# Another order for the seven products of the joined third product, and VectorE in place of GpSimd for low parts

### Which function is being tuned?

```python
B, H, S, D = 4, 12, 448, 64
scores = cap * tanh(q @ k.T / sqrt(D) / cap)
x = softmax(scores) @ v                 # heads side by side: 1792 tokens x 768
x = (sigmoid(x @ w_gate) * (x @ w_val)) @ w_out     # 768 -> 1536 -> 768
h = x @ w_in                            # the third product, 768 -> 2048
return (h * cos(h)) @ w_out2            # the fourth product, 2048 -> 768
```

### What was edited?

The groups of a unit are issued as 1, 5, 2, 6, 3, 7, 4 instead of 1, 5, 2, 3, 6, 7, 4, and interleaved with the next unit in another way. ScalarE rounds the first two blocks of the next quad (`round_quad_first`) one unit ahead and the last block (`round_quad_last`) apart from it, with a semaphore of its own that group 4 waits for. The loops of ScalarE and VectorE follow the new order. In the fourth product, the low parts of the weight sums (12 tiles of 128x1024) go from GpSimd's queue to VectorE's.

```diff
-    third_order = [(0, 1), (0, 5)]
-    for unit in range(U3):
-        third_order += [(unit, 2), (unit, 3), (unit, 6), (unit + 1, 1), (unit, 7), (unit + 1, 5), (unit, 4)]
+    third_order = [(0, 1), (0, 5), (0, 2)]
+    for unit in range(U3 - 1):
+        third_order += [(unit, 6), (unit, 3), (unit + 1, 1), (unit, 7), (unit + 1, 5), (unit + 1, 2), (unit, 4)]
+    third_order += [(U3 - 1, 6), (U3 - 1, 3), (U3 - 1, 7), (U3 - 1, 4)]
...
@@ GpSimd @@
-            for m in range(GROUPS4):
-                if is_sum(m):
-                    low_of_sum4(m)
@@ TensorE, third_group @@
                 if i == 4:
+                    e.wait_ge(s_arnd2, j + 1)
                     e.wait_ge(s_c22, j + 1)
@@ ScalarE @@
+            turns(0, "11")
+            round_quad_first(1)
             for j in range(U3):
+                cosine(j, "11")
                 if j > 0:
-                    cosine(j - 1, "22")
                     turns(j - 1, "21")
-                turns(j, "11")
-                if j > 0:
-                    cosine(j - 1, "21")
                 if j == U3 - 1:
                     for k in range(ZK, 2 * ZK):
                         g_operand_high(0, k)
-                cosine(j, "11")
-                if j + 1 < U3:
-                    round_quad(j + 1)
+                if j > 0:
+                    cosine(j - 1, "21")
                 turns(j, "12")
                 if j + 1 < U3:
                     first_copy(j + 1)
...
                 turns(j, "22")
+                if j + 1 < U3:
+                    round_quad_last(j + 1)
+                cosine(j, "22")
+                if j + 1 < U3:
+                    turns(j + 1, "11")
+                if j + 2 < U3:
+                    round_quad_first(j + 2)
@@ VectorE @@
+            def low_of_sum4(m):
+
+                if m < GROUPS4 and is_sum(m):
+                    e.wait_ge(s_rnd4, m + 1)
+                    e.tensor_tensor(lo4(m), lo4_whole(m), f32(hi4(m)), ALU.subtract).then_inc(s_low4, 1)
...
             fifth(0)
+            angles(0, "11")
             for j in range(U3):
                 if j > 0:
                     h21(j - 1)
-                    times_cosine(j - 1, "22")
+                times_cosine(j, "11")
+                if j == U3 - 1:
+                    for k in range(ZK):
+                        g_operand_low(0, k)
+                if j > 0:
                     angles(j - 1, "21")
-                angles(j, "11")
+                sixth(j)
+                h12(j)
                 if j > 0:
                     times_cosine(j - 1, "21")
-                sixth(j)
-                h12(j)
-                if j + 1 < U3:
-                    times_cosine(j, "11")
-                    angles(j, "12")
-                    h22(j)
-                else:
+                angles(j, "12")
+                if j == U3 - 1:
                     for k in range(ZK, 2 * ZK):
                         g_operand_low(0, k)
-                    h22(j)
-                    times_cosine(j, "11")
-                    angles(j, "12")
+                h22(j)
+                times_cosine(j, "12")
+                angles(j, "22")
+                if j + 1 < U3:
+                    fifth(j + 1)
+                else:
                     for k in range(2 * ZK, GK):
                         g_operand_low(0, k)
-                times_cosine(j, "12")
+                times_cosine(j, "22")
                 if j + 1 < U3:
-                    fifth(j + 1)
+                    angles(j + 1, "11")
...
+                    if k in (4, 6, GK + 1):
+                        low_of_sum4(QUADS * (n + 1) + {4: 0, 6: 1, GK + 1: 2}[k])
```

More of the change, by code:

```diff
@@ L111 @@
 FORMS_OUT = ("11", "12", "22", "21")
-FORMS = ("11", "12", "22", "21")
 PADS = 1 + 2 + 1 + 2
@@ L271, in build @@
     s_qlowld = [sem(f"quad_low_loaded{p}") for p in range(LO)]
-    s_sum, s_sumhi, s_sums, s_arnd = sem("quad_summed"), sem("sums_hi_done"), sem("sums_split"), sem("quad_rounded")
+    s_sum, s_sumhi, s_sums, s_arnd = sem("quad_summed"), sem("sums_hi_done"), sem("sums_split"), sem("first_row_rounded")
+    s_arnd2 = sem("last_block_rounded")
     s_zadd, s_zophi, s_zop = sem("z_added"), sem("z_operand_hi_done"), sem("z_operand_split")
@@ L507, in all_heads_done @@
         e.wait_ge(s_o, 2 * (B * PAIRS - ALONE))
-    third_order = [(0, 1), (0, 5)]
-    for unit in range(U3):
-        third_order += [(unit, 2), (unit, 3), (unit, 6), (unit + 1, 1), (unit, 7), (unit + 1, 5), (unit, 4)]
-    third_order = [(unit, i) for unit, i in third_order if unit < U3]
+    third_order = [(0, 1), (0, 5), (0, 2)]
+    for unit in range(U3 - 1):
+        third_order += [(unit, 6), (unit, 3), (unit + 1, 1), (unit, 7), (unit + 1, 5), (unit + 1, 2), (unit, 4)]
+    third_order += [(U3 - 1, 6), (U3 - 1, 3), (U3 - 1, 7), (U3 - 1, 4)]
+    form_order = [(0, "11"), (0, "12"), (0, "22")]
+    for unit in range(1, U3):
+        form_order += [(unit, "11"), (unit - 1, "21"), (unit, "12"), (unit, "22")]
+    form_order += [(U3 - 1, "21")]
     def third_done(j, i):
@@ L569, in form_no @@
     def form_no(j, form):
-        return len(FORMS) * j + FORMS.index(form)
+        return form_order.index((j, form))
     def is_sum(m):
@@ L1067, in sum_quad @@
                     rest(s_lo[j % 2][:, at, :], out[:, at, :], s_hi[j % 2][:, at, :]).then_inc(s_sums, 1)
-            def low_of_sum4(m):
-                e.wait_ge(s_rnd4, m + 1)
-                rest(lo4(m), lo4_whole(m), hi4(m)).then_inc(s_low4, 1)
             for b in range(B):
@@ L1725, in alone, with round_quad_first, round_quad_last @@
                     exp_alone(tiles[1])
-            def round_quad(j):
+            def round_quad_first(j):
                 e.wait_ge(s_sum, 4 * j + 4)
-                whole = quad_whole_of(j)
-                e.activation(quad_of(j)[:, 0:2 * ZK, :], whole[:, 0:2 * ZK, :], ACT.Copy)
-                e.activation(quad_of(j)[:, 3 * ZK:4 * ZK, :], whole[:, 3 * ZK:4 * ZK, :], ACT.Copy).then_inc(s_arnd, 1)
+                e.activation(quad_of(j)[:, 0:2 * ZK, :], quad_whole_of(j)[:, 0:2 * ZK, :], ACT.Copy).then_inc(s_arnd, 1)
+            def round_quad_last(j):
+                e.wait_ge(s_sum, 4 * j + 4)
+                at = slice(3 * ZK, 4 * ZK)
+                e.activation(quad_of(j)[:, at, :], quad_whole_of(j)[:, at, :], ACT.Copy).then_inc(s_arnd2, 1)
             def turns(j, form):
@@ L1809, in _ @@
                     e.activation(warm[:, :], half_pi[:, :], ACT.Sin)
-                    round_quad(0)
+                    round_quad_first(0)
+                    round_quad_last(0)
                 second_product(b)
@@ L1843, in _ @@
                         g_operand_high(0, k)
-            cosine(U3 - 1, "22")
             turns(U3 - 1, "21")
@@ L2319, in _ @@
                     h21(j - 1)
-                    times_cosine(j - 1, "22")
+                times_cosine(j, "11")
[3 more added lines that the diff above has]
+                if j > 0:
                     angles(j - 1, "21")
-                angles(j, "11")
+                sixth(j)
+                h12(j)
                 if j > 0:
                     times_cosine(j - 1, "21")
-                sixth(j)
-                h12(j)
-                if j + 1 < U3:
-                    times_cosine(j, "11")
-                    angles(j, "12")
-                    h22(j)
-                else:
+                angles(j, "12")
+                if j == U3 - 1:
                     for k in range(ZK, 2 * ZK):
                         g_operand_low(0, k)
-                    h22(j)
-                    times_cosine(j, "11")
-                    angles(j, "12")
+                h22(j)
[4 more added lines that the diff above has]
+                else:
                     for k in range(2 * ZK, GK):
                         g_operand_low(0, k)
-                times_cosine(j, "12")
+                times_cosine(j, "22")
                 if j + 1 < U3:
-                    fifth(j + 1)
[L2342 to L2345, removed]
+                    angles(j + 1, "11")
             h21(U3 - 1)
-            times_cosine(U3 - 1, "22")
             angles(U3 - 1, "21")
```

### What did one profiled run look like?

The page is one execution under the profiler, slowest core; times in us unless marked ns, Lnnn a source line. Parts: engine busy times, 40 slices in busy tenths (PEclk is TensorE's granted clock), DMA queues, the critical chain, the costliest instruction groups (busy, mean ns, idle before and its releaser), DMA issues.

```text
span 1273.4 us, 16844 instructions
## 1 busy us (share of the span) xinstructions
PE 1200.5 (94%) x5763; PEld 1077.0 (85%) x5763; DVE 761.7 (60%) x1342; ACT 616.0 (48%) x1143; POOL 693.7 (54%) x574
## 2 busy tenths in 40 slices
PE   8999999999999999999999998879999887786999
PEld 6779998999999899999999887769988776685898
DVE  8941168877653788766423697751223656768682
ACT  8931155576422676666503766651122344447341
POOL 7969968889643366644353466641633344632350
PEclk8999999999999999999999999889999988889999
DMA  5579978787556778787777787667977712114333
GB/s 163 160 255 323 314 254 268 231 248 254 174 204 227 236 253 253 237 267 241 226 255 236 218 239 227 174 189 249 335 288 288 271 50 81 62 60 156 123 130 116
DMA packets 133044, 271.63 MB, mean 213 GB/s; under 512 B 50400, under 2 KB 60384, under 8 KB 132960
## 3 DMA queue, kind: packets, MB, share of 16 engines
q1 hardware_dynamic: 129360, 265.05, 63.6%
q10 hardware_dynamic: 3600, 5.51, 1.2%
HBM read 202.15 MB, written 52.69 MB: 200 GB/s over the span
## 4 chain that ended last, share of the span: by engine, by line
PE 77%; ACT 5%; issue 4%; DVE 4%; DMA 3%; SPq 3%; POOL 3%; ACTq 0%; POOLq 0%; DVEq 0%
PE acc L1218 17%; PE acc L1219 17%; PE acc L1220 17%; PE acc L1367 4%; PE acc L1368 3%; PE acc L1369 3%; PE acc L1170 2%; PE s_ps L1115 2%; PE s_ps L1116 2%; PE s_ps L1367 2%; PE s_ps L1368 2%; PE s_ps L1369 2%; SPq L698 2%; ACT prob L1493 1%; PE t_ps L1190 1%
## 5 line engine op out<-in xcount | busy, mean ns | idle before, releaser
L1218 PE MATMUL acc<-x_hi,w_hi 128*128 128x448 f32 x576 | 212.0, 368 | 0.7 <-DMA w_hi<-w_pair 0.7
L1219 PE MATMUL acc<-x_lo,w_hi 128*128 128x448 f32 x576 | 211.6, 367 | 0.0
L1220 PE MATMUL acc<-x_hi,w_lo 128*128 128x448 f32 x576 | 211.5, 367 | 0.0
L872 POOL TENSOR_TENSOR w_lo<-w_lo_whole,w_hi 128x768 fp32r<-128x768 f32 (+1 forms) x76 | 164.9, 2172 | 76.3 <-ACT w_hi L1779 70.9
L1218 PE MATMUL acc<-h_hi,w_hi 128*128 128x448 f32 x480 | 178.7, 372 | 2.8 <-DMA w_hi<-w_pair 2.8
L1219 PE MATMUL acc<-h_lo,w_hi 128*128 128x448 f32 x480 | 176.8, 368 | 0.0
L1220 PE MATMUL acc<-h_hi,w_lo 128*128 128x448 f32 x480 | 176.5, 368 | 0.0
L872 POOL TENSOR_TENSOR pt_lo<-pt_lo_whole,pt_hi 128x1344 fp32r<-128x1344 f32 x24 | 74.3, 3094 | 138.5 <-ACT pt_hi L1537 138.3
L2052 DVE SCALAR_TENSOR_TENSOR acc<-scratch,acc 128x448 f32<-128x448 f32 x48 | 30.0, 626 | 147.7 <-PE acc L1220 147.6
L1218 PEld LDWEIGHTS acc<-x_hi,w_hi 128*128 128x128 f32 x576 | 108.6, 189 | 10.6 <-DMA w_hi<-w_pair 1.0
L1219 PEld LDWEIGHTS acc<-x_lo,w_hi 128*128 128x128 f32 x576 | 108.6, 189 | 9.6 <-issue 0.2
(11 more groups left out here) (307 smaller groups left out, 2903.2 us busy)
## 6 DMA issues: line engine op xcount, KB each, us to landing
w_lo<-w_pair SPq DMA_DIRECT2D x132, 384.0 KB, 4.4
w_hi<-w_pair SPq DMA_DIRECT2D x108, 384.0 KB, 4.6
w_lo_whole<-w SPq DMA_DIRECT2D x52, 384.0 KB, 3.9
w_pair<-w_lo SPq DMA_DIRECT2D x52, 384.0 KB, 4.5
qk_in_whole<-qk SPq DMA_DIRECT2D x37, 512.0 KB, 5.4
w_pair<-w_hi SPq DMA_DIRECT2D x36, 384.0 KB, 5.0
w_lo<-w_pair SPq DMA_DIRECT2D x21, 512.0 KB, 4.5
w_hi_whole<-w SPq DMA_DIRECT2D x21, 512.0 KB, 4.4
```

The source lines that it names most:

```text
L872: return e.tensor_tensor(out, whole, f32(hi), ALU.subtract)
L1218: e.matmul(out[:, 0:S], w_hi[u % HI][:, wb, :], a_hi[:, kb, :], start=first, stop=False)
L1219: e.matmul(out[:, 0:S], w_hi[u % HI][:, wb, :], a_lo[:, kb, :], start=False, stop=False)
L1220: return e.matmul(out[:, 0:S], w_lo[u % LO][:, wb, :], a_hi[:, kb, :], start=False, stop=last)
```

### How long did it take before?

| What | Value |
|---|---|
| time, median of 3 (lowest, highest) | 1269.2 us (1268.91, 1269.59) |
| profiled execution: its time, its span | 1275.53 us, 1273.4 us |
| TensorE busy over the span | 1200.5 us (94%) |
| VectorE, ScalarE, GpSimd busy over the span | 761.7, 616.0, 693.7 us |
| 1040 to 1060 us (third product, joined): TensorE, VectorE, ScalarE, GpSimd busy, granted clock | 16.61, 13.18, 8.36, 9.94 us, 0.84 |
| 1160 to 1180 us (early in the fourth): the same | 12.07, 15.35, 14.57, 11.34 us, 0.89 |
| 1200 to 1220 us (fourth): the same | 20.00, 19.29, 11.37, 13.11 us, 1.00 |
| starts of neighbouring matmuls, at full granted clock (1049.71 to 1053.64) | 0.207 us apart |
| the same after a long wait (1058.12 to 1062.97) | 0.37 us apart |

### Faster or slower?

New time over old: 0.9671, so faster.

| | before | after |
|---|---|---|
| median (4 runs each, same chip) | 1269.06 us | 1225.09 us (1223.05 to 1235.09) |
| ratio | | 0.9671, 95% interval 0.9618 to 0.9725 |
| profiled execution: time, span | 1275.53, 1273.4 us | 1235.09, 1233.3 us |
| joined third, first matmul to the fourth's first | 148.49 us | 124.30 us |
| joined fourth, from there to the end | 117.35 us | 105.45 us |

The change made the kernel faster by about 44 us, inside the range. The profiled execution of the kernel after was the slowest of its four; a second profile of it is read with the last experiment. The two traces are 40.1 us apart: 24.2 us come from the third and 11.9 us from the fourth. The other 4.0 us are ahead of the joined third, where no instruction was changed: over the eight traces of this study it starts between 1003.1 and 1007.6 us, and in the two of the kernel after 2.6 us apart.

A forecast was written before the change was run, and what follows sets the result against it. The prediction took TensorE to be bound by hand-offs, not its own work. Its terms, 33 us from the third, minus 2 in the last unit, plus 8 from the fourth, gave 39 us: 1230 us, range 1219 to 1244.

The forecast's parts named there:

- less 8 for VectorE: Joined third: VectorE and ScalarE alternating keep a unit above 13.0 us; 1.2 us lost seven times, 8 us.
- A wait costs 5.8 us, seven of them 41 us: Joined third: TensorE's waits of 3.4 to 3.6 us plus 2.3 us of slow matmuls, about 41 us in all.
- the 19.1 us of the forecast: Joined third, kernel before: time from one unit's first group to the next, against 13.0 us for its 63 matmuls.
- Two or three groups between each group and the sum that needs it: Joined third, new order: groups of 1.86 us stand between each group and the sum or copy needing it.
- VectorE and ScalarE become the limit, 14.2 us a unit: Joined third after the change: their alternation, 13.0 us a round plus the slow cosine product, sets 14.2 us a unit.
- Minus 2 us in the last unit: End of the joined third: low parts ahead of the sixth and seventh sums make it tighter, costing 2 us.
- The fourth gives 8 us: Fourth product: the 7.2 us wait on GpSimd's low parts and the slow matmuls behind it fall away, about 8 us.
- the feared overload of VectorE: Fourth product: twelve low parts at 3 us each on VectorE's queue, plus short waits, about 1280 us; slower: 0.03.

The follow-up runs named there:

- the last experiment: Kernel before with early rounding and low parts on VectorE, 1229.22 us, run beside the unchanged kernel after, 1229.71 us; kernel before 1268.31 us.

### Why was the prediction right, and where its steps were off?

**The main cause.** The forecast of 1230 us (1219 to 1244) held: 1225.1 us, and 1229.7 us when measured again. The main cause of the gain is one place in ScalarE's queue: the rounding of the next quad stood behind a cosine that waits for VectorE, and TensorE waited 3.4 to 3.6 us for it at the head of six units, then ran 7 to 15 matmuls at the half level of the granted clock (1.2 GHz, 0.37 us apart instead of 0.207). With only that rounding moved up, ahead of two cosines, the kernel took 1241.2 us against 1269.9 us, 28.7 us less, and a unit took 13.6 us instead of 18.5 us. The second cause is the move of the low parts from GpSimd to VectorE: alone it gave 9.9 us. The two small edits together took 1229.2 us and the whole change 1229.7 us beside it.

The total fits better than its terms. I had 31 us for the third (41 for the waits, less 8 for VectorE, less 2 in the last unit) and 8 us for the fourth. The first profile of the kernel after has 24.2 and 11.9 us, with 4.0 us ahead of both that the change did not touch; a second profile has 33.2, 9.0 and 1.4 us. That errors of opposite sign met near 1230 us is partly luck.

**"A wait costs 5.8 us, seven of them 41 us": the mechanism was right, the count was off by one.** Six waits were for the rounding. A unit took 18.5 us on average (the 19.1 us of the forecast alternated with 18.0) and 13.0 us where TensorE waited for nothing, so a wait cost 5.5 us and the six 33 us. The seventh, 3.64 us at 1016.84 us, was before group 3 of unit 0, which waits for the fifth sum; VectorE was still busy with the operands (2.26 us for some that took 0.61 us later). In the other kernels with the old order that wait was 2.1 to 2.5 us; in the new order, where group 6 goes first, it came to 0.8 us and another 0.8 us, and at the least to 0.2 us. This is the one wait that the reordering of the products does shorten, by 0.5 to 3 us.

**"Two or three groups between each group and the sum that needs it" as the source of the gain: not borne out.** The old order of the products lost only 0.3 to 0.6 us a unit to the sums once the rounding was early. I had credited rounding and reorder with one sum and never asked which did it; the whole change with its low parts left on GpSimd gained 28.4 us, the early rounding alone 28.7 us. The new order even suffers more from the collision told next: with VectorE's product at 2.2 us a unit took 14.8 us in it and 13.6 us in the old order. Only without the collision is it the shorter one (13.0 us). Side by side the whole change had a ratio of 0.9668 (0.9621 to 0.9716) and the two edits 0.9678 (0.9651 to 0.9706): no difference can be seen, and one of a few microseconds either way stays open. No run has the new order with the rounding in its old place.

**"VectorE and ScalarE become the limit, 14.2 us a unit": right in kind, and not one number.** In the first profile of the kernel after a unit took 14.8 us, with TensorE waiting 1.5 to 1.8 us for the sixth sum; in a second profile of the same kernel 13.0 us from the fourth unit on, with no such wait. The difference is VectorE's product of result 22 with its cosine, an operation on two SBUF tiles: 2.19 us when GpSimd's subtraction starts ahead of it and 0.62 us when it doesn't. With that product and its first angle operation reading PSUM in place of one of their two SBUF tiles (which computes something else, in the same number of operations), the units took 13.02 us and the kernel 1220.9 us. So the alternation of the two engines by itself fits into TensorE's 13 us, and the collision is what was over it. The mean of 1.81 us in the trace before hid two values (six of 2.20 us, two of 0.62 us), and a forecast of 14.2 us lay between two ways to run.

The Trainium skill, "SBUF — State Buffer", section "Who interferes with whom", states this: a VectorE instruction with two SBUF inputs contends with a GpSimd instruction that reads SBUF; the port pair that the two share is an exclusive lock, and the issue order decides who is blocked. The traces agree: VectorE started 0.13 us late and took 2.19 us; it started 0.06 us early, took 0.62 us, and GpSimd's operation took 1.26 us instead of 0.84.

**"Minus 2 us in the last unit": about right.** The waits around the end of the third came to 2.84 and 2.36 us after, against 1.25, 0.72, 1.89 and 0.71 us before, 0.6 us more, and eight matmuls of the last group ran 0.37 us apart, which is another 1.3 us.

**"The fourth gives 8 us": about right.** It gave 9.9 us alone. In the traces it took 117.35 us before and 105.45 us after, 11.9 us, of which some 2 us are another thing (the two spacings of matmuls, last section): a second profile of the kernel after, whose matmuls had the spacing of the kernel before, had 108.4 us, 9.0 us less. VectorE does a low part in 1.22 us, as I had estimated, and lost nothing by it: with GpSimd idle, those of its other operations that had averaged 0.89 to 1.16 us came down to 0.62 us, and its busy time in the fourth fell from 72.3 to 69.9 us with the low parts included. I had not counted on that, and it is why the feared overload of VectorE (busy 19.3 of 20 us in one stretch before) didn't come: part of that busy time was blocked time.

### What carries over to other kernels?

When an engine stands still for the same few microseconds in every round, find the one operation that ends the wait and look at its place in its own queue before reordering the whole round: here two lines moved gave 28.7 us, and the rewritten schedule 28.4 us. Don't take a blocked engine's busy time for its load: the product that took now 0.62 us, now 2.2 us was waiting for a neighbour, and reading one operand from PSUM, or taking the neighbour's work away, brought it back to 0.62 us. Where an operation's mean hides two durations, look at both before the mean is put into a forecast; here the same program ran its units in two ways, so profile more than once.

### What did the runs show of the hardware that I had not expected?

The collision has two stable forms. Where VectorE's product starts 0.06 us ahead of GpSimd's rounding, the units come to take 13.0 us; where it starts 1.04 us behind it, and so 0.13 us behind the subtraction, they take 14.8 us; and either form holds for several units. One trace of the kernel after has six long units, the other one long and then short ones, and the kernel with the new order and the low parts on GpSimd five long and then a short one. What tips a unit over is not known. Executions of the kernel after ranged from 1222.1 to 1235.1 us, those of the version without the collision from 1219.5 to 1223.2 us. That the two forms explain this spread is not shown: the two traced executions were 9.0 us apart in the third and 3.5 us in all.

TensorE's matmuls of 448 columns had two spacings at full granted clock, 0.2027 and 0.2067 us, each held over stretches of many microseconds. Some of the changes fell at a wait. In the fourth product it was 0.2027 us in the first profile of the kernel after and 0.2067 us in the second and in the kernel before. Over its 504 matmuls that is 2.0 us. Nothing here tells what chooses between them. The Trainium skill, "TensorE: Matmul & The Clock Gate", section "Back-to-back issue gap", gives N/2.4 + 2.5 ns for the isolated gap and says that this over-counts at large N in a stream. An estimate from the formula for 448 columns is 189 ns; both spacings measured here are above it, so for this kernel it is too low, not too high.
